# A four-batch recurrent attention kernel: the second batch's decays prepared on ScalarE and TensorE, three normalisations and six weight transfers placed elsewhere

## The chip, the cores and the metric

The kernel runs on one core of one Trainium2 chip. The metric is the device time of one execution in microseconds (us). A profiled execution also gives its span, from the first to the last instruction. Lower is better.

## The reference, cut to what matters

Three layers follow one another. The first is a recurrence with complex decays, over 4 batches of 8 heads, 768 positions and 48 channels:

```python
mag = np.sqrt(a_re * a_re + a_im * a_im)
scale = np.minimum(mag, 0.999) / (mag + 1e-06)
a_re_n, a_im_n = (a_re * scale, a_im * scale)
for t in range(S):
    ...
    S_re, S_im = (new_re + kv, new_im)
    y[:, :, t] = np.einsum('bhd,bhde->bhe', q[:, :, t], S_re)
```

The second is a soft mixture of 8 experts (logits, a softmax over tokens and one over slots, `w1`, relu, `w2`). The third is a dense layer, `relu(x @ w_in)`, squared, times `w_out`. All is float32.

## The kernel before, in words

**Batches and chunks.** The recurrence is computed in chunks of 128 positions, 6 chunks to a batch (`NC`), 24 in all (`n`). For each batch the running products of the decays are needed first. VectorE makes them in a sequence of small steps that it calls the chain: `init_products`, 15 `product_step`s (lines 757, 759 and 763), 3 `block_step`s (770 to 786), `square_sums` (792) for two parts, and four `turn_factors` steps (810 to 827). The work is laid out in passes `p` from 0 to 4. In pass `p` the chain of batch `p` runs beside the six chunks of batch `p-1`; pass 0 has a chain and no chunks. `go(p, x)` runs chain steps up to a share `x` of the pass, by a hand-made table of costs, and `fill(p)` puts one between two dependent operations.

**Preparing a batch's decays.** Before its chain can start, a batch's raw decays (`RAW`, three tiles `t` of 128x768 for each plane, real and imaginary) are normalised. ScalarE squares both planes (`take_squares`, 360 and 361), VectorE adds them (`norm2`, 708), ScalarE takes the root and the overshoot above 0.999 (`root`, 367 and 371), the logarithm (`log_mag`, 376) and the exponential of its negative (`inv_mag`, 382), which is one over the magnitude. VectorE multiplies the two (`excess`, 726), and then both raw planes (`normalise`, 731, 128x1536). Batch 1 is so prepared in pass 0, batch 2 in pass 1, batch 3 in pass 2. The sums are spread over chunks 1 and 2 of the pass, the excesses lie among the turn factors at its end, and the three `normalise` open the next pass. SyncE reloads a raw tile (246) when `an_ready` says that its `normalise` is done.

**From chain to chunk.** At the end of a pass ScalarE takes logarithms of the summed squares (`log_sums`, 402), an exponential for the first chunk (`exponential`, 408), negates parts of the next batch's decays (`sign_planes`, 417 to 420, three operations a tile, nine in all), and then does the exponential for the other five chunks. `init_products` (741) waits for all nine.

**A chunk.** VectorE makes `key_query(n, 0)` (853), `weigh(n)` (835, which waits for the exponential), `key_query(n, 1)` and `build_turn(n)` (865). SyncE spreads the result over partitions with six transfers (`stack`, 265). TensorE then does `scores` (1093), and the outputs of the chunk before (1133, 1136), the next state (1111, 1114), transposes (1162) and logits (1150), with short dummy products between (`keep_busy`, 1079). Its order is fixed. `logits(m)` waits until the state copies of the chunks up to `m + 1` are made:

```python
pe.wait_ge(s_copied, turns(min(m + 2, NT)))
```

ScalarE copies keys (427), states (433), outputs (439), logits (446) and so on, also in a fixed order. Before chunk 18, the first of batch 3, TensorE issues 20 dummy products instead of one.

**Weights.** The experts' weights are 16 tiles of 1536 KB. The first six are loaded by ScalarE's queue in 12 halves (`load_half`, 351): halves 0 to 5 at the head of chunks 0 to 5 of pass 3, halves 6 to 11 within the chunks of pass 4, behind the second key copy. SyncE issues the other ten (280) when the recurrence nears its end.

## Time and profile before

| | |
|---|---|
| Runs, median of 3 | 627.82 us (626.1 to 628.58) |
| Profiled execution | 626.63 us, span 624.9 us |
| Mean granted TensorE clock | 0.974 |
| TensorE busy | 512.4 us, 82% of the span |
| VectorE busy | 401.3 us, 64% |
| ScalarE busy | 351.6 us, 56% |
| GpSimd busy | 138.4 us, 22% |

Pass 0 takes the first 77 us or so, the 24 chunks go on to about 356, the experts to about 400, and the dense layer takes the rest. TensorE has no product from about 16.5 to 77.8 us. The profiled execution outlasts its span by 1.7 us, and is 1.2 us shorter than the median of the runs, within their spread of 2.5 us.

### The profile page before, as it was taken

To read this page: it belongs to the slowest core of one execution; us is meant where nothing else is said; L and a number is where in the kernel's file an instruction comes from. 1 tells how busy PE (TensorE), PEld (TensorE's weight loads), DVE (VectorE), ACT (ScalarE), POOL (GpSimd) and SP (SyncE) were. 2 spreads that over 40 slices of the span, in tenths; PEclk is the share of its full clock that TensorE was granted. 3 is DMA by queue.
4 is the path that set the end of the run, shared out by engine and by line. 5 is a ranking of instruction groups with operands and counts; after the bars stand their busy time and mean duration, and the time that the engine had idled before them with its cause. 6 is when DMAs were issued, how large, how long until landed. Compare 5 with 4: busy or idle time off the path is not lost.

```text
span 624.9 us, 11741 instructions
## 1 busy us (share of the span) xinstructions
PE 512.4 (82%) x4566; PEld 386.1 (62%) x4566; DVE 401.3 (64%) x660; ACT 351.6 (56%) x596; POOL 138.4 (22%) x120
## 2 busy tenths in 40 slices
PE   1000087995999959998999887999999999999997
PEld 1000045774676746776788633478888888888886
DVE  5699999899999999996552150399533333332322
ACT  5746732789577963357334311486555556565553
POOL 7000000000000000000000000066655555555553
PEclk9999987998999979999999998999999999999999
DMA  7400168473647456886877999200101001010101
GB/s 269 131 20 0 30 165 211 109 159 96 194 134 177 92 139 176 205 226 160 235 230 245 422 426 434 97 1 1 52 0 42 10 1 50 2 51 1 51 1 51
DMA packets 40455, 79.59 MB, mean 127 GB/s; under 512 B 7248, under 2 KB 28880, under 8 KB 38864
## 3 DMA queue, kind: packets, MB, share of 16 engines
q1 hardware_dynamic: 38672, 69.41, 37.3%
q10 hardware_dynamic: 1728, 9.44, 4.2%
q8 instruction: 36, 0.59, 0.4%
q14 instruction: 19, 0.16, 0.1%
HBM read 55.12 MB, written 4.72 MB: 96 GB/s over the span
## 4 chain that ended last, share of the span: by engine, by line
PE 63%; DVE 21%; ACT 6%; issue 5%; DMA 3%; SPq 1%; DVEq 0%; ACTq 0%
PE ps L1363 10%; PE ps L1359 10%; PE ps L1360 10%; PE ps L1093 7%; PE ps L1079 4%; PE ps L1333 3%; DVE tt L757 3%; DVE tt L759 3%; DVE big L763 3%; PE ps L1136 2%; PE ps L1133 2%; PE ps L1150 2%; PE ps L1253 2%; DVE big L731 2%; DMA stk<-xout 2%
## 5 line engine op out<-in xcount | busy, mean ns | idle before, releaser
L1058 DVE TENSOR_TENSOR qs<-rs 128x512 f32<-128x512 f32 x96 | 83.1, 865 | 118.4 <-ACT rs L630 118.4
L693 POOL TENSOR_TENSOR hlo<-qs,hhi 128x512 fp32r<-128x512 f32 x96 | 126.1, 1314 | 131.4 <-DVE qs L1058 127.2
L1079 PE MATMUL ps<-ident 128*32 128x512 bf16 x274 | 79.1, 398 | 61.2 <-DVE xout L853 61.2
L1359 PE MATMUL ps<-hhi,who 128*128 128x512 f32 x285 | 111.0, 389 | 0.0
L1360 PE MATMUL ps<-hhi,wlo 128*128 128x512 f32 x285 | 110.9, 389 | 0.0
L630 ACT ACTIVATE rs<-ps 128x512 f32<-128x512 f32 x96 | 57.4, 598 | 82.2 <-PE ps L1333 82.1
L1093 PE MATMUL ps<-stk 112*128 112x224 f32 (+1 forms) x384 | 78.8, 361 | 10.9 <-DMA stk<-xout 10.9
L1093 PEld LDWEIGHTS ps<-stk 112*128 112x128 f32 x384 | 69.9, 199 | 21.7 <-DMA stk<-xout 15.7
L1363 PE MATMUL ps<-hlo,who 128*128 128x512 f32 x285 | 80.5, 391 | 0.1
L685 POOL MEMSET sinz<- 128x768 f32 x1 | 0.7, 737 | 338.3 <-PE ps L1136 338.3
L1079 PEld LDWEIGHTS ps<-ident 128*32 128x32 bf16 x274 | 22.4, 98 | 85.4 <-DVE xout L853 61.5
L634 ACT ACTIVATE hhi<-rs 128x512 fp32r<-128x512 f32 x96 | 60.8, 633 | 3.1
L1363 PEld LDWEIGHTS ps<-hlo,who 128*128 128x128 f32 x285 | 53.2, 188 | 12.1 <-POOL hlo L693 1.3
L1359 PEld LDWEIGHTS ps<-hhi,who 128*128 128x128 f32 x285 | 53.5, 188 | 11.2
L1360 PEld LDWEIGHTS ps<-hhi,wlo 128*128 128x128 f32 x285 | 53.5, 188 | 11.1
L874 DVE TENSOR_TENSOR asb<-ps,mask 128x512 f32<-128x512 f32 x48 | 32.3, 684 | 22.3 <-ACT kts L427 13.8
L853 DVE TENSOR_TENSOR xout<-big,xq 128x768 f32<-128x768 f32 x48 | 45.7, 953 | 0.5
L427 ACT ACTIVATE kts<-ps 128x384 f32<-128x384 f32 x40 | 19.4, 485 | 46.0 <-PE ps L1093 46.0
L1333 PE MATMUL ps<-cst,ust 128*128 128x512 f32 x96 | 37.4, 392 | 0.2 <-DVE ust L1040 0.2
L1136 PE MATMUL ps<-asb,vr 128*48 128x128 f32 x384 | 35.5, 273 | 0.0
L1133 PE MATMUL ps<-stk,st 112*48 112x128 f32 x320 | 31.8, 276 | 0.0
L1150 PE MATMUL ps<-xts,phs 112*32 112x128 f32 x576 | 27.5, 288 | 2.0 <-issue 1.5
(160 smaller groups left out, 816.4 us busy)
## 6 DMA issues: line engine op xcount, KB each, us to landing
stk<-xout SPq DMA_DIRECT2D x144, 128.0 KB, 3.5
wt<-in_w SPq DMA_DIRECT2D x10, 1536.0 KB, 17.8
big<-in_a_all SPq DMA_DIRECT2D x12, 768.0 KB, 5.4
xq<-in_xq SPq DMA_DIRECT2D x24, 384.0 KB, 4.2
wt<-in_w ACTq DMA_DIRECT2D x12, 768.0 KB, 5.7
vr<-in_v_all SPq DMA_DIRECT2D x24, 192.0 KB, 4.3
out<-ost SPq DMA_DIRECT2D x5, 768.0 KB, 3.5
wins<-in_w_in SPq DMA_DIRECT2D x1, 3072.0 KB, 23.2
```

Source lines behind the costliest of these rows:

```text
L630: nc.scalar.activation(rs[:, i % NQS, :], ps[:, i % 2, :], ACT.Relu).then_inc(relu_ready, 1)
L634: nc.scalar.activation(hhi[:, i % NHS, :], rs[:, i % NQS, :], ACT.Square).then_inc(hi_ready, 1)
L693: pool.tensor_tensor(hlo[:, i % NHS, :], qs[:, i % NQS, :], hhi[:, i % NHS, :].bitcast(F32), ALU.subtract).then_inc(lo_ready, 1)
L853: dve.tensor_tensor(o, e, x, ALU.mult).then_inc(kq_ready, 1)
L1058: dve.tensor_tensor(qs[:, i % NQS, :], rs[:, i % NQS, :], rs[:, i % NQS, :], ALU.mult).then_inc(sq_ready, 1)
L1079: nc.tensor.matmul(ps[P - SL:P, bank, :], idb[:, 0:SL], idle, start=True, stop=True)
L1093: last = nc.tensor.matmul(ps[:, h // 2, h % 2 * SK:h % 2 * SK + cols], x[:, 0:CH], x[:, CH:CH + cols], start=True, stop=True)
L1136: last = nc.tensor.matmul(y, vr[:, n % NV, h * D:(h + 1) * D], asb[:, n % 2, h], start=(c == 0), stop=True)
L1333: nc.tensor.matmul(ps[:, i % 2, :], ust[:, f * P:(f + 1) * P], cst[:, t * TW:(t + 1) * TW], start=True, stop=True).then_inc(g_done, 1)
L1359: nc.tensor.matmul(accs[k], wh[k], hi, start=(f == 0), stop=False)
L1360: nc.tensor.matmul(accs[k], wl[k], hi, start=False, stop=False)
L1363: last = nc.tensor.matmul(accs[k], wh[k], lo, start=False, stop=(f == F2B - 1))
```

## The change

In pass 0 ScalarE does the whole preparation of batch 1 in one run, `first_prepare`, before all else. The two additions of the squares become products with the identity in TensorE, accumulated in PSUM and read from there by the root. The product of `excess` becomes a sum of logarithms, ln(overshoot + 1e-6) - ln(magnitude + 1e-6): two products, one with a negated identity (`minus`), read from PSUM by the exponential. VectorE has no `norm2` and no `excess` for batch 1. Its three `normalise` are placed so: the first in chunk slot 4 of pass 0, the second in slot 5, both among the chain steps, the third between `key_query(0, 0)` and `weigh(0)`. The last `normalise` of batch 0 is split in two, the imaginary plane first. GpSimd makes two more constants. In pass 3, `load_half` moves behind the second key copy: halves 0 and 1 in chunk 0 (n = 12), half `c + 1` in chunk `c`. The exponential for the first chunk of batch 3, at n = 16, moves ahead of `copy_state(16)` and `copy_sums`.

```diff
+        def pre_ps(t):
+            return ps[:, PRE[t]:PRE[t] + 2, 0:HP]
+        PRE = [0, 2, 6]
+        minus = asb[:, 0, 0, :]
...
+                if b == 1 and t == DT - 1:
+                    sp.wait_ge(real_ready, 1)
...
+            def first_prepare():
+                for t in range(DT):
+                    take_squares(1, t)
+                for t in range(DT):
+                    act.wait_ge(m2_ready, DT + t + 1)
+                    u = grid(U_ + t * PT, [HP, 2], [1, HP])
+                    nc.scalar.activation(u, pre_ps(t), ACT.Sqrt).then_inc(mag_ready, 1)
+                    overshoot(1, t)
+                for t in range(DT):
+                    log_mag(1, t)
+                    act.wait_ge(over_ready, DT + t + 1)
+                    r = grid(R_ + t * PT, [1, PT])
+                    nc.scalar.activation(r, r, ACT.Ln, bias=eps[:, 0:1]).then_inc(over_log, 1)
+                for t in range(DT):
+                    act.wait_ge(ratio_done, t + 1)
+                    v = grid(V_ + t * PT, [HP, 2], [1, HP])
+                    nc.scalar.activation(v, pre_ps(t), ACT.Exp).then_inc(p_ready, 1)
...
-                    if p == B - 1:
-                        if c == 0:
-                            act.wait_ge(an_ready, DT * B)
-                        load_half(c)
-
-                    if p < B - 1:
+                    if p == 0 and c == 0:
+                        first_prepare()
+                    elif 0 < p < B - 1:
...
+                    if p == B - 1 and c < NC - 1:
+                        if c == 0:
+                            act.wait_ge(an_ready, DT * B)
+                            load_half(0)
+                        load_half(c + 1)
...
                     if p == B - 1 and c == NC - 2:
                         log_sums(p, 0)
                         log_sums(p, 1)
+                        exponential(p, 0, 1)
                     if 0 <= n < NT and has_turn(n):
                         copy_state(n)
...
-                    if p == B - 1 and c == NC - 2:
-                        exponential(p, 0, 1)
...
+            const(pool.memset(minus, 0.0))
+            const(pool.affine_select(out=minus, in_=minus, compare_op=ALU.not_equal, fill=-1.0, base=0, pattern=[[-1, P]],
+                                     channel_multiplier=1))
...
             def normalise(b, t):
                 dve.wait_ge(p_ready, DT * b + t + 1)
+                if b == 0 and t == DT - 1:
+                    for c in (1, 0):
+                        dve.scalar_tensor_tensor(out=grid(PL[0] + c * PF + t * PT, [1, PT]), in0=grid(V_ + t * PT, [1, PT]),
+                                                 scalar=1.0, in1=grid(RAW + c * PF + t * PT, [1, PT]), op0=ALU.subtract,
+                                                 op1=ALU.mult, reverse0=True).then_inc(an_ready if c else real_ready, 1)
+                    return
...
-                if 1 <= p < B:
+                if 2 <= p < B:
                     for t in range(DT):
                         normalise(p, t)
...
+                        if n == 0:
+                            normalise(1, DT - 1)
                         weigh(n)
...
+                    if p == 0 and c >= 4:
+                        normalise(1, c - 4)
...
                         for t in range(DT):
-                            if p == 0 or t == DT - 1:
+                            if p and t == DT - 1:
                                 excess(p + 1, t)
                             one(p)
...
+            def pre_sums(t, from_log):
+                if from_log:
+                    pe.wait_ge(over_log, t + 1)
+                    pe.wait_ge(log_ready, DT + t + 1)
+                else:
+                    pe.wait_ge(squares, DT - 1 + 2 * (t + 1))
+                for h in range(2):
+                    x = t * PT + h * HP
+                    o = ps[:, PRE[t] + h, 0:HP]
+                    nc.tensor.matmul(o, ident[:], grid((R_ if from_log else U_) + x, [1, HP]), start=True, stop=False)
+                    last = nc.tensor.matmul(o, minus if from_log else ident[:], grid(V_ + x, [1, HP]), start=False, stop=True)
+                last.then_inc(ratio_done if from_log else m2_ready, 1)
...
+            for t in range(DT):
+                pre_sums(t, False)
+            for t in range(DT):
+                pre_sums(t, True)
             pe.wait_ge(kq_ready, 1)
             keep_busy(20)
```

## Rows read from the trace of the kernel before

**Rows 1.** The page: busy times, and GB/s moved in 40 slices of the span.

```profile
PE 512.4 (82%) x4566; PEld 386.1 (62%) x4566; DVE 401.3 (64%) x660; ACT 351.6 (56%) x596; POOL 138.4 (22%) x120
...
GB/s 269 131 20 0 30 165 211 109 159 96 194 134 177 92 139 176 205 226 160 235 230 245 422 426 434 97 1 1 52 0 42 10 1 50 2 51 1 51 1 51
```

**Rows 2.** The chain that ended last, pass 0 to 1: start us, us, what.

```profile
71.83 5.00 DVE big L731 x3
```

**Rows 3.** Timeline of the engines, batch 0's last normalise and its first sign operation.

```profile
26.29 1.76 DVE L731 SCALAR_TENSOR_TENSOR big<-big 128x1536 f32<-128x1536 f32 x1
...
28.08 0.52 ACT L417 ACTIVATE big<-big 128x384 f32<-128x384 f32 x1 [1.17 <-DVE big L731]
```

**Rows 4.** Timeline, VectorE: three product steps, a sum between the first two; a block step.

```profile
34.11 0.46 DVE L757 TENSOR_TENSOR tt<-big 128x288 f32<-128x288 f32 x1
...
36.22 0.45 DVE L757 TENSOR_TENSOR tt<-big 128x288 f32<-128x288 f32 x1
...
37.56 0.46 DVE L757 TENSOR_TENSOR tt<-big 128x288 f32<-128x288 f32 x1
...
57.00 0.23 DVE L770 COPY pexp<-big 128x144 f32<-128x144 f32 x1
```

**Rows 5.** Timeline, VectorE: first turn factor and last sum of squares, passes 0 and 3.

```profile
67.56 0.19 DVE L810 TENSOR_TENSOR tu<-a,big 128x30 f32<-128x30 f32 x1
...
71.08 0.75 DVE L792 TENSOR_TENSOR big<-big 128x576 f32<-128x576 f32 x1
...
282.69 0.18 DVE L810 TENSOR_TENSOR tu<-a,big 128x30 f32<-128x30 f32 x1
...
283.98 0.75 DVE L792 TENSOR_TENSOR big<-big 128x576 f32<-128x576 f32 x1
```

**Rows 6.** Timeline, ScalarE and VectorE: preparation's logarithms, and the start of pass 1.

```profile
54.49 2.58 ACT L376 ACTIVATE big<-big,eps 128x768 f32<-128x768 f32 x3
...
77.62 0.55 DVE L835 TENSOR_TENSOR xq<-xq,big 128x384 f32<-128x384 f32 x1
...
78.02 0.52 ACT L420 ACTIVATE big<-big 128x384 f32<-128x384 f32 x1
...
79.95 0.17 DVE L741 COPY a<-big 128x36 f32<-128x36 f32 x1
```

**Rows 7.** Timeline: second key copy of n = 12, stacks 13 and 16, scores 13 and 14.

```profile
235.59 0.48 ACT L427 ACTIVATE kts<-ps 128x384 f32<-128x384 f32 x1
235.79 3.79 SPq L265 DMA_DIRECT2D stk<-xout  x6
242.79 3.29 PE L1093 MATMUL ps<-stk 112*128 112x224 f32 x16 [0.36 <-DMA stk<-xout]
...
253.34 3.29 PE L1093 MATMUL ps<-stk 112*128 112x224 f32 x16 [0.86 <-DMA stk<-xout]
...
265.53 4.57 SPq L265 DMA_DIRECT2D stk<-xout  x6
```

**Rows 8.** Timeline, ScalarE and TensorE at n = 16: state copy, exponential, logits.

```profile
285.36 0.47 ACT L433 ACTIVATE st<-ps 112x384 f32<-112x384 f32 x1
...
285.93 0.75 PE L1150 MATMUL ps<-xts,phs 112*32 112x128 f32 x15 [1.50 <-issue]
...
286.22 1.28 ACT L408 ACT_TABLE_LOAD   x1
...
287.51 0.55 ACT L408 ACTIVATE big<-big 128x384 f32<-128x384 f32 x1
```

**Rows 9.** Timeline, TensorE: scores 0 and 1.

```profile
86.30 4.98 PE L1093 MATMUL ps<-stk 112*128 112x224 f32 x16 [2.56 <-DMA stk<-xout]
...
98.39 6.34 PE L1093 MATMUL ps<-stk 112*128 112x224 f32 x16 [4.21 <-DMA stk<-xout]
```

**Rows 10.** Windows: us, busy of each engine (instructions), PEclk, DMA share, GB/s.

```profile
90.00:91.00 1.00, 1.00 (x4) 0.67 (x2) 1.00 (x3) 0.00 (x0) 0.00 (x0) 0.50 0.00 0
```

**Rows 11.** Timeline, TensorE: the fourth pair of experts.

```profile
378.32 4.18 PE L1253 MATMUL ps<-wt,sinz 128*32 128x512 f32 x24 [5.86 <-issue]
```

More of the change, by code:

```diff
@@ L183, in program @@
         log_ready, inv_ready, p_ready, an_ready = sem("log_ready"), sem("inv_ready"), sem("p_ready"), sem("an_ready")
+        over_log, ratio_done, real_ready = sem("over_log"), sem("ratio_done"), sem("real_ready")
         m_squares, m_log, m_ready, signed = sem("m_squares"), sem("m_log"), sem("m_ready"), sem("signed")
@@ L197, in program @@
         NP = NX // 2
-        NCONST = 18
+        NCONST = 20
         C_INIT = 3
@@ L539, in _ @@
                         load_half(NC + c)
-                    if p < B - 1:
+                    if 0 < p < B - 1:
                         if c == 1:
@@ L568, in _ @@
                     if p < B - 1:
-                        if c == 2:
+                        if p and c == 2:
                             root(p + 1, 2)
-                        elif c == 3:
+                        elif p and c == 3:
                             log_mag(p + 1, 2)
@@ L722, in excess @@
             def excess(b, t):
-                dve.wait_ge(inv_ready, DT * b + t + 1)
+                dve.wait_ge(inv_ready, DT * (b - (b > 1)) + t + 1)
                 dve.wait_ge(over_ready, DT * b + t + 1)
@@ L739, in init_products @@
                 dve.wait_ge(an_ready, DT * (b + 1))
+                dve.wait_ge(real_ready, 1)
                 first = grid(e, [PT, 2 * DT], [2, NC])
@@ L949, in _ @@
                             build_turn(n)
-                    if p < B - 1 and 1 <= c < 3:
-                        if p:
-                            fill(p)
+                    if 0 < p < B - 1 and 1 <= c < 3:
+                        fill(p)
                         norm2(p + 1, c - 1)
@@ L981, in _ @@
                         go(p, hi)
-                    if p < B - 1 and c == 2:
+                    if 0 < p < B - 1 and c == 2:
                         norm2(p + 1, 2)
```

## The prediction

> **What bounds the kernel now.** I read the page first, then the chain of waits from the start to the experts, then the timeline of one engine at a time wherever the chain changes engine. The page says only that no engine is full over the whole span [rows 1]. The chain says who is late in each stage. Up to 90 us it lies on VectorE almost without a break: the chain steps of batch 0, then the three normalisations of batch 1 in a row, 5.00 us [rows 2]. From scores(1) on it lies on TensorE until the end of pass 1, then on ScalarE's signs, then on VectorE again through pass 2 and into pass 3. At scores(14) it goes through the stack transfers back to TensorE [rows 7], and stays there, but for one wait in logits(15) [rows 8], until the experts. There TensorE waits 5.86 us for weights [rows 11]. Those weights come out of a stream that runs at 422 to 434 GB/s in three whole slices [rows 1] and that starts only when chunk 20's outputs are done. So whatever the recurrence gains or loses before that point arrives at the end in full, and the dense layer behind it is not touched.
>
> **The change part by part, pass 0.**
>
> The last normalisation of batch 0 is split. Its 1.76 us for 1536 columns end at 28.05, and the first sign operation starts at 28.08 [rows 3]. A plane alone has 768 columns, for which VectorE takes some 0.95 (an estimate: half of 1.76, and a little for the start of an instruction). The signs start 0.8 us earlier, and the real plane is done before they are. Gain 0.8.
>
> The three sums leave VectorE. Product steps follow each other every 1.34 us (36.22 to 37.56), and the one with a sum in it takes 2.11 (34.11 to 36.22) [rows 4]. That is 0.77 each, 2.3 in all.
>
> The three excesses leave the turn factors. With them the stretch from the first factor to the last sum of squares takes 3.52 us, and in pass 3, where there are none, 1.29 [rows 5]. Gain 2.2. The waits between dependent factors show in the 1.29 already.
>
> Two of the three normalisations are moved ahead of the end of this chain. They cost 5.00/3 = 1.67 each [rows 2], 3.3 in all, and delay it by that. Nothing covers them: VectorE has no idle time there. So the last sum of squares comes 0.8 + 2.3 + 2.2 - 3.3 = 2.0 us earlier, at 69.1 in place of 71.08.
>
> Behind it come two paths. On VectorE all three normalisations lie before init_products both now and then, so it gets there 5.3 us earlier, at 74.6 in place of 79.95. On ScalarE come the logarithm, the table load, the exponential and the nine signs. They end at 78.54 [rows 6], 7.46 after the last sum of squares began, so at 76.5 to 76.6. Today these signs are done 1.4 us before VectorE wants them. After the change VectorE waits 2 us for them. The gain at init_products is 3.3 us and not 5.3: the moved normalisations are no longer in VectorE's way, but they stand before ScalarE's. weigh(0), at 77.62 now [rows 6], gains about 5, and the six transfers of stack 0 with it, but scores(1) hangs on key_query(1), behind init_products. Nothing in passes 1 and 2 is changed, so 3.3 it stays until pass 3.
>
> The new work must be hidden. A float32 product of 224 columns takes 3.29/8 = 0.41 us at full clock and 6.34/8 = 0.79 at half [rows 7, 9], so one of 384 columns 0.7 or 1.4, and the four of a tile 2.8 or 5.4. TensorE is idle there. ScalarE needs 21 operations of 0.86 (2.58/3, [rows 6]) and three table loads of 1.28 [rows 8]. With the first six products at half clock and the tiles one behind the other, the first exponential is done at about 50, the third at 56. VectorE asks for the first one behind the copy at 57.00 [rows 4], which comes 3.1 us earlier, at 54. It is hidden, with 4 us to spare at the first tile and more at the others. GpSimd's two constants and SyncE's extra wait cost nothing: TensorE and the reload of tile 2 are not waiting for anything that late.
>
> **Pass 3, half weights.** Today half 0 goes out at the head of chunk 12. After the change halves 0 and 1, 1536 KB together, go out when the second key copy of n = 12 ends, at 236.07 [rows 7]. The six transfers of stack 13 are issued from 235.79 to 239.58. They will share the DMA engines. The one case before that is like it is stack 16: with one half under way its six took 4.57 us in place of 3.79 [rows 7], 0.78 more. Two halves would be 1.56 more. scores(13) waits for that stack already, by 0.36 us, and TensorE gets 0.86 of slack back before scores(14) [rows 7]. Cost 1.56 - 0.86 = 0.7. The bounds are 0 and the whole transfer at the stream's rate, 1536 KB at 425 GB/s = 3.7, less 0.86, so 2.8. What the move gives is nothing: at the head of a chunk the transfer's 0.3 us delays exponentials that the flips, behind the scores, don't wait for.
>
> The Trainium skill says it more generally ("DMA: Bandwidth & Descriptors", section "Issuing engines are not separate DMA queues"): transfers started by different engines run on the same 16 DMA engines and interleave. The 4.57 us row agrees. It speaks against this part of the change.
>
> **Pass 3, the exponential.** It moves ahead of copy_state(16). It brings a table load, 1.28, and 0.55 for itself [rows 8]. The copy starts 1.83 later than at 285.36. logits(15) starts at 285.93, right after that copy, having waited 1.50 [rows 8]. From there TensorE has no gap up to scores(18): the 20 dummy products are issued in any case. So TensorE loses 1.83. VectorE gets weigh(18) 0.8 earlier, but the stack of chunk 18 wasn't what scores(18) waited for. Cost 1.8, with bounds of 0 (if scores(18) had slack that I don't see) and 1.8.
>
> The Trainium skill gives a higher price ("ScalarE: Activation LUTs", section "What ACT_TABLE_LOAD costs"): about 1.28 us for the load and 1.38 for a drain. By that the copy would be 3.2 late. Here the load at 286.22 ends at 287.50 and the exponential starts at 287.51 [rows 8], so the measurement leaves no room for the drain and 1.83 stands.
>
> **The clock.** TensorE's idle time in front of logits(15) grows from 1.50 to 3.3 us. After 1.50 the products are at full speed [rows 8]. After 2.56 scores(0) began so, and then fell to a granted clock of 0.50, which is 1.2 GHz, and took 4.98 in place of 3.29 [rows 9, 10]. After 4.21 scores(1) took 6.34 [rows 9]. 3.3 lies nearer to 2.56, so I take 4.98 - 3.29 = 1.7. The bounds are 0 and 3.05. All later work is TensorE's, so nothing hides it.
>
> **The sum.** -3.3 + 0.7 + 1.8 + 1.7 = +0.9 us. Without the clock's part it is -0.8. The profiled execution took 626.63, the median is 627.82; I put the sum on the middle, 627.2, and get 628.1 us.
>
> **Rivals.**
>
> *The costs of pass 3 stay away.* The six stack transfers win against the halves, and logits(15) or scores(18) has slack. Then -3.3, 624.5 by the median. If scores(1) also found TensorE at full clock, up to 3 more. For it: the stack's landings are short however busy the engines are. Against it: the 1.50 us wait in logits(15) ends exactly with the copy. Chance 0.22, most of it just past the border to faster.
>
> *TensorE cools at scores(13) too.* This is the rival on the slow side. The late stack 13 makes TensorE's 0.36 us of waiting 1.9 or more. It decides if the wait passes some 2.5 us, the shortest that was followed by a fall [rows 9]. Price: stack 2.8 in place of 0.7, and another 1.7 to 3.05. -3.3 + 2.8 + 1.8 + 1.7 + 1.7 = +4.7, 632. Chance 0.15.
>
> *The preparation is late.* If TensorE stays at half clock in all its tiles, and it pauses between sums and logarithms, the first exponential comes at 58 in place of 50, VectorE waits 4 us there, and ScalarE, still in the preparation, starts the squares for the chain's end late, 2.6 more. The gain of pass 0 turns into a loss of 3: some +7 in all, 635. The longest burst at half speed here is the 6.34 us of scores(1) [rows 9]; with bursts like that the first exponential comes at 53, still in time. So 0.05.
>
> *Pass 0 gives less.* If the signs or the first normalisation lag for a reason that no row shows, the front gain is 1 to 2, and the result +2 to +3. Chance 0.08. The forecast, with or without the clock's fall, has 0.50.
>
> **How the numbers follow.** A change of 0.5%, 3.1 us, is about what a measurement of this kernel can tell from none. The forecast's case runs from -0.8 to +2.3 and so lies within it; so does the weak pass 0. The first rival gives most of "faster", the second and third "slower". Faster 0.20, same 0.61, slower 0.19. The range goes from 624.0, the first rival with a little more, to 631.5, just short of the second: it leaves out some 0.2.
>
> **What would show it.** init_products of batch 1 at about 76.7, with VectorE idle 1.5 to 2 us before it for ScalarE's signs; if it comes at 75, the signs aren't the limit. The first moved normalisation without a wait. Scores(1) 3.3 us earlier than 98.39, scores(13) only some 2 earlier than 242.79, and its wait on the stack longer than 0.36. TensorE's wait in logits(15) at 3.3 us and the granted clock at 0.50 soon after; if the clock holds, the result is 1.7 better. The experts' wait near 5.9 as now: if it shrinks, part of what the recurrence lost or gained was taken up by the stream of weights, and my rule that it arrives in full is wrong. A much faster kernel would mean that pass 3 does not cost what I say.

## The result: 0.9% slower, and the profile after

The changed kernel took 633.19 us (median of 6 runs, 627.48 to 636.99), the kernel before 626.96 on the same chips. The ratio is 1.0086, with a 95% interval of 1.0054 to 1.0118. One of the changed kernel's six, 636.99, counts as a slow execution, and the ratio leaves it out. The prediction was 628.1 with a range to 631.5, and gave "slower" 0.19. It was wrong.

The profiled execution of the changed kernel took 627.48 us, the shortest of the six. Its trace shows each mechanism, but it has fewer of the losses than the median run has. A second profile, of the same kernel under the label e4_after_again (634.21 us), is read beside it.

From the page of the changed kernel: TensorE's busy time, its granted clock, the bytes moved, and the group of all scores products. These answer to [rows 1]:

```profile
PE 536.2 (86%) x4614; PEld 400.0 (64%) x4614; DVE 396.3 (63%) x655; ACT 353.9 (57%) x599; POOL 138.8 (22%) x122
...
PEclk9688578997999968999999989999999999999999
...
GB/s 268 144 8 0 71 166 169 176 93 189 167 124 141 70 120 267 171 190 168 185 243 216 420 424 437 147 2 1 52 1 37 15 0 51 1 52 0 52 0 52
...
L1157 PE MATMUL ps<-stk 112*128 112x224 f32 (+1 forms) x384 | 81.0, 368 | 16.3 <-DMA stk<-xout 16.3
```

The last line is the one to read: TensorE waited 16.3 us for stacks in front of its scores. In the kernel before, the same group waited 10.9 us:

```profile
L1093 PE MATMUL ps<-stk 112*128 112x224 f32 (+1 forms) x384 | 78.8, 361 | 10.9 <-DMA stk<-xout 10.9
```

Of the 5.4 us more, 1.7 lie before scores(0) and scores(1), where TensorE is now ready earlier, and 3.0 before scores(12) to scores(16), where they are a loss.

Timeline of the changed kernel, pass 0 and the start of pass 1, on VectorE, ScalarE and TensorE. It answers to [rows 3, 5, 6, 9]:

```profile
25.91 1.83 DVE L771 SCALAR_TENSOR_TENSOR big<-big 128x768 f32<-128x768 f32 x2
26.91 0.52 ACT L448 ACTIVATE big<-big 128x384 f32<-128x384 f32 x1 [0.37 <-DVE big L771]
...
49.62 0.81 ACT L398 ACTIVATE big<-ps 128x768 f32<-128x768 f32 x1
...
53.75 1.75 DVE L775 SCALAR_TENSOR_TENSOR big<-big 128x1536 f32<-128x1536 f32 x1
...
68.66 0.75 DVE L837 TENSOR_TENSOR big<-big 128x576 f32<-128x576 f32 x1
...
76.16 0.18 DVE L786 COPY a<-big 128x36 f32<-128x36 f32 x1 [1.39 <-ACT big L451]
...
83.39 6.03 PE L1157 MATMUL ps<-stk 112*128 112x224 f32 x16 [6.12 <-DMA stk<-xout]
...
94.64 4.98 PE L1157 MATMUL ps<-stk 112*128 112x224 f32 x16 [2.32 <-DMA stk<-xout]
```

The preparation is hidden: the first exponential is done at 50.4, and the normalisation that needs it starts at 53.75 without a wait. The last sum of squares comes at 68.66, init_products at 76.16 after 1.39 us of waiting for ScalarE's signs. scores(1) is 3.75 us earlier than in [rows 9].

Timeline of the changed kernel, pass 3, on all queues. It answers to [rows 7, 8]:

```profile
230.97 3.79 SPq L276 DMA_DIRECT2D stk<-xout  x6
...
231.98 3.13 ACTq L362 DMA_DIRECT2D wt<-in_w  x2
...
235.21 0.60 ACT L470 ACTIVATE xts<-ps 128x512 f32<-128x512 f32 x1 [3.00 <-issue]
...
241.99 4.98 PE L1157 MATMUL ps<-stk 112*128 112x224 f32 x16 [2.77 <-DMA stk<-xout]
...
287.77 0.54 ACT L439 ACTIVATE big<-big 128x384 f32<-128x384 f32 x1
...
288.22 0.47 ACT L464 ACTIVATE st<-ps 112x384 f32<-112x384 f32 x1
```

And the chain of waits in the same passes: the pieces in which a stack lands or logits(15) waits.

```profile
234.15 7.79 DMA stk<-xout
...
269.16 7.25 DMA stk<-xout
...
285.80 2.99 issue
```

A stack is six transfers, and a DMA piece runs from the start of the last of its six issues to the landing. So measured, stack 13 takes 7.8 us; TensorE waits 2.77 us for it, and scores(13) takes 4.98. In the kernel before the same takes 3.8 (the last issue starts at 238.98 and ends at 239.58, and scores(13) follows the landing at 242.79, [rows 7]). Stack 16 takes 7.25, where it took 4.3. The state copy, behind the exponential, makes logits(15) wait 2.99 us in place of 1.50.

How far ahead or behind the recurrence is, in us against the kernel before, at the start of some scores and at the fourth pair of expert products:

| kernel | scores 2 | 12 | 13 | 14 | 16 | 18 | experts |
|---|---|---|---|---|---|---|---|
| changed, first profile | -5.1 | -4.6 | -0.8 | -0.1 | +1.5 | +2.9 | +2.2 |
| changed, second profile | -4.1 | -3.5 | +0.3 | +1.0 | +3.8 | +6.9 | +6.0 |
| e1_front_only | -4.1 | -3.6 | -2.9 | -3.1 | -3.1 | -3.1 | -4.2 |
| e2_halves_only | -0.7 | -0.2 | +4.4 | +6.6 | +7.3 | +6.8 | +7.4 |
| e3_exp_only | 0.0 | +0.3 | +0.5 | -0.2 | +0.5 | +3.9 | +4.8 |

So pass 0 gives, stack 13 takes it back, and what follows makes it a loss: stacks 15 and 16, for which TensorE now waits too, from scores(14) to scores(16) 1.5 us in the first profile and 2.8 in the second, and then logits(15), 1.4 and 3.0 up to scores(18).

### The profile page after: what moved, and what is told of

It is laid out like the page before. It is cut to its first block, busy times and chain, and to the rows that moved or that the text cites. A ratio compares the mean times of both kernels' runs of the same rounds, so it can differ in the third digit from the quotient of the medians.

```text
span 625.7 us, 11840 instructions
## 1 busy us (share of the span) xinstructions
PE 536.2 (86%) x4614; PEld 400.0 (64%) x4614; DVE 396.3 (63%) x655; ACT 353.9 (57%) x599; POOL 138.8 (22%) x122
## 4 chain that ended last, share of the span: by engine, by line
PE 60%; DVE 18%; ACT 7%; DMA 6%; issue 4%; SPq 3%; ACTq 0%; DVEq 0%
PE ps L1431 10%; PE ps L1427 10%; PE ps L1428 10%; PE ps L1157 7%; DMA stk<-xout 5%; PE ps L1128 4%; PE ps L1401 3%; SPq L276 3%; DVE tt L802 2%; DVE big L808 2%; DVE tt L804 2%; PE ps L1200 2%; PE ps L1321 2%; PE ps L1197 2%; PE ps L1343 2%
## 5 line engine op out<-in xcount | busy, mean ns | idle before, releaser
L1128 PE MATMUL ps<-ident 128*32 128x512 bf16 x274 | 81.7, 409 | 15.8 <-DVE xout L898 15.8
L1157 PE MATMUL ps<-stk 112*128 112x224 f32 (+1 forms) x384 | 81.0, 368 | 16.3 <-DMA stk<-xout 16.3
L1157 PEld LDWEIGHTS ps<-stk 112*128 112x128 f32 x384 | 71.9, 205 | 27.9 <-DMA stk<-xout 22.4
```

The source lines that it names most:

```text
L1128: nc.tensor.matmul(ps[P - SL:P, bank, :], idb[:, 0:SL], idle, start=True, stop=True)
L1157: last = nc.tensor.matmul(ps[:, h // 2, h % 2 * SK:h % 2 * SK + cols], x[:, 0:CH], x[:, CH:CH + cols], start=True, stop=True)
```

## The experiments

"Before" is the kernel before, timed beside it on the same chip.

| kernel | median us (lowest to highest) | before | ratio, 95% interval |
|---|---|---|---|
| e1_front_only | 625.77 (622.89 to 627.77) | 627.09 | 0.9972 (0.9948 to 0.9997) |
| e2_halves_only | 633.98 (632.76 to 634.44) | 627.09 | 1.0105 (1.0083 to 1.0127) |
| e3_exp_only | 632.26 (631.92 to 633.56) | 627.09 | 1.0085 (1.0065 to 1.0104) |
| e4_after_again | 631.12 (628.27 to 635.98) | 627.09 | 1.0071 (1.0033 to 1.0108) |
| e5_no_halves | 626.53 (625.39 to 628.8) | 627.36 | 0.9987 (0.9962 to 1.0011) |
| e6_halves_warm | 631.7 (629.63 to 633.67) | 627.36 | 1.0067 (1.0046 to 1.0088) |
| e7_exp_warm | 628.84 (626.35 to 631.66) | 627.36 | 1.0027 (1.0004 to 1.0051) |
| e8_front_warm | 622.38 (618.67 to 623.05) | 627.36 | 0.9917 (0.9885 to 0.995) |
| e9_one_half | 630.4 (626.91 to 632.57) | 626.68 | 1.0057 (1.0037 to 1.0078) |
| e10_norms_late | 621.82 (620.48 to 624.76) | 626.68 | 0.9931 (0.9909 to 0.9952) |
| e11_after_warm | 630.99 (628.56 to 634.58) | 626.68 | 1.0081 (1.0058 to 1.0104) |
| e12_best | 619.16 (617.69 to 621.3) | 626.68 | 0.9883 (0.9863 to 0.9903) |
| e13_first_two | 632.44 (631.32 to 635.33) | 626.82 | 1.0092 (1.007 to 1.0114) |
| e14_two_at_head | 626.93 (623.19 to 629.03) | 626.82 | 1.0001 (0.998 to 1.0022) |

### Each part alone

**e1_front_only** is the changed kernel with both edits of pass 3 undone.

> Pass 0 as changed, pass 3 as before: the half weights at the heads of the chunks, the exponential behind copy_sums. Theory A (all of the loss lies in pass 3, most of it in half weights that meet the stack of chunk 13): scores(12) stays some 4.6 us earlier than before, scores(18) too, and the time is 3 to 5 us below before, ratio 0.992 to 0.995, with no more scatter than before. Rival B (the front costs time in executions other than the profiled one, by TensorE's clock or a late preparation): the time is no better than before, and scatters like the changed kernel's 627 to 637.

The recurrence is 3.1 us ahead from scores(14) on, where 3.3 was predicted, and init_products starts at 76.16. The runs give 0.28% (0.03 to 0.52), 1.8 us (0.2 to 3.3), where 3 to 5 were expected.

**e2_halves_only** is the kernel before with this edit, made within each chunk behind the second key copy:

```diff
-                    if p == B - 1:
-                        if c == 0:
-                            act.wait_ge(an_ready, DT * B)
-                        load_half(c)
...
+                    if p == B - 1 and c < NC - 1:
+                        if c == 0:
+                            act.wait_ge(an_ready, DT * B)
+                            load_half(0)
+                        load_half(c + 1)
```

> The kernel before with the six half weights of pass 3 moved, nothing else. Theory A: stack 13 lands some 4 us late, scores(13) with it, and the loss at scores(17) is 4 to 5 us; the time is 4 to 9 us above before, and scatters more, as the landing depends on how the two queues interleave. Rival B: within 1 us of before. A third view, that only the pair of halves after the front's shift collides, expects 0 to 1 too.

Chain of waits of this kernel at stack 13, from the start of its last issue:

```profile
239.06 8.09 DMA stk<-xout
```

Its timeline of TensorE there:

```profile
247.19 6.34 PE L1093 MATMUL ps<-stk 112*128 112x224 f32 x16 [4.26 <-DMA stk<-xout]
```

Its windows (us, busy time of TensorE, of its weight load, of VectorE, ScalarE and GpSimd, then the granted clock, the DMA share and GB/s):

```profile
244.00:246.00 2.00, 0.00 (x0) 0.00 (x0) 2.00 (x5) 0.00 (x0) 0.00 (x0) 1.00 1.12 174
246.00:248.00 2.00, 0.81 (x2) 0.77 (x3) 2.00 (x5) 0.00 (x0) 0.00 (x0) 0.72 1.02 294
248.00:250.00 2.00, 2.00 (x7) 1.75 (x7) 0.00 (x1) 0.00 (x0) 0.00 (x0) 0.50 0.77 139
```

The six issues took 4.24 us in place of 3.79, hardly more. From the start of the last one to the landing it took 8.09 in place of 3.8, 4.3 more. TensorE waited 4.26, was granted half its clock, and scores(13) took 6.34 in place of 3.29. With 0.7 predicted for two halves, the whole cost was 6.6 us (5.2 to 8.0).

**e3_exp_only** is the kernel before with the exponential of chunk 18 moved ahead of copy_state(16):

```diff
                         log_sums(p, 0)
                         log_sums(p, 1)
+                        exponential(p, 0, 1)
...
-                    if p == B - 1 and c == NC - 2:
-                        exponential(p, 0, 1)
```

> The kernel before with only the exponential at n = 16 ahead of copy_state. By the prediction TensorE waits 3.3 us in logits(15) in place of 1.5, the time is 1.8 us above before, and 3.5 if the clock falls. The rival that scores(18) had slack expects 0.

The timeline of TensorE at logits(15) in this kernel, against 0.75 and 1.50 in [rows 8]:

```profile
288.33 1.29 PE L1149 MATMUL ps<-xts,phs 112*32 112x128 f32 x15 [3.37 <-issue]
```

Its windows:

```profile
286.00:288.00 2.00, 0.00 (x0) 0.00 (x0) 0.27 (x2) 1.97 (x4) 0.00 (x0) 1.00 0.14 8
288.00:290.00 2.00, 1.67 (x26) 1.50 (x27) 1.77 (x3) 0.98 (x3) 0.00 (x0) 0.53 0.10 9
```

The wait is 3.37, predicted 3.3, and the clock falls right behind it. scores(17) is 3.9 later, 3.4 of it since scores(16), predicted 3.5. The runs say 5.3 us (4.1 to 6.5). The trace shows where the rest lies: scores(21), in pass 4, waited for its stack.

```profile
329.81 3.29 PE L1092 MATMUL ps<-stk 112*128 112x224 f32 x16 [1.00 <-DMA stk<-xout]
```

In the kernel before it had no wait. Here stack 21 took 7.7 us to land and there 5.4. At scores(23) the lag is 5.0 us, at the first product of the dense layer 5.3.

**e4_after_again** is the changed kernel once more, for a second trace.

> The changed kernel as it is, for another look at one execution. Theory A: in an execution of 632 to 634 us the extra 5 us over the profiled one of 627.5 lie in later landings of stacks 13 to 16, and the front is the same to 0.5 us. Rival B: they lie before scores(12). A third view: they lie in the experts, whose weights wait was 3.2 us there.

Its chain of waits:

```profile
270.41 8.38 DMA stk<-xout
```

and its timeline of TensorE at logits(15):

```profile
291.16 1.19 PE L1214 MATMUL ps<-xts,phs 112*32 112x128 f32 x15 [2.99 <-issue]
```

Both differ from the first profile, in the same program. Stack 16 landed in 8.38 us in place of 7.25, after issues that were 1.1 later. And the same wait of 2.99 us was followed by products at half clock, where in the first profile they had stayed at 0.75. From scores(14) to scores(18) the first profile lost 2.9 us, the second 5.8. At the first product of the dense layer the second profile is 6.7 us behind the first: 1.2 of it from before scores(12), 2.9 from this stretch, and 3.1 from behind scores(23), less 0.4 won in between. So the theory that the late stacks make all of it holds for less than half.

**e5_no_halves** keeps the front and the exponential and puts the halves back at the heads.

> The changed kernel with the half weights put back at the heads of the chunks; the new preparation in pass 0 and the moved exponential stay. By the single parts so far (front alone -1.3 by the medians and -3.1 in its trace up to the experts, exponential alone +5.2) the two add to +2 to +4, so 629 to 631 us. Additive theory: scores(13) at 239.9, logits(15) with a wait of 3.4 us and a granted clock of 0.50 behind it, scores(17) at 288.7 (that is 3.9 later than in the front-only kernel). Rival: the two parts interfere (another state of the DMA engines or of the clock at logits(15)), then scores(17) lies more than 1 us from 288.7.

Timeline of TensorE at logits(15):

```profile
284.23 0.75 PE L1213 MATMUL ps<-xts,phs 112*32 112x128 f32 x15 [3.35 <-issue]
```

scores(17) starts at 287.27, 1.4 us earlier than the sum of the parts, 288.7: the rival's sign. But 0.4 of it were there at scores(16), and TensorE's first products in logits(15) were still at full speed, 0.75 us; the clock fell only behind them, and stretched scores(17) to 2.52 in place of 2.05. From scores(16) to scores(18) the loss is 3.5 us, in e3 3.4. So up to there the parts do add, and the trace gives no sign that one disturbs the other. At scores(18) the recurrence is 0.1 us ahead of the kernel before, and the runs are 0.8 us faster (2.4 faster to 0.7 slower), where 2 to 4 slower was expected. The runs are also closer together, 625.4 to 628.8, where those of the changed kernel lie 7.7 to 9.5 us apart. Against the changed kernel, then, the halves alone make 5 to 6 us of the loss. The wide scatter goes with them here, but not with them alone: e2 has the same halves, and its four runs lie 1.7 us apart.

### Where and how many halves

**e9_one_half** moves the halves as in e2, but one per chunk (`load_half(c)` behind the second key copy of chunk `c`).

> The kernel before with every half weight moved behind the second key copy, but one per chunk: half c in chunk c, so that half 0 and half 1 don't go out together. It tells doubling from place. Doubling theory: stack 13 lands 4 us late because 1536 KB are in flight with it; with 768 KB it is like stack 16 of the kernel before, some 0.8 us late, less than needed to cool TensorE, so scores(14) lies about 0.5 to 1 us later and the time is 628 (ratio 1.001). Place theory: any half that goes out just as a stack is issued costs its landing 3 to 4 us, and then every chunk with a half loses, or the first at least: scores(14) some 4 to 7 us later and the time 632 or more.

Chain of waits of this kernel at stack 13:

```profile
237.62 6.50 DMA stk<-xout
```

Timeline of TensorE:

```profile
244.16 4.98 PE L1092 MATMUL ps<-stk 112*128 112x224 f32 x16 [2.62 <-DMA stk<-xout]
```

The landing took 6.50, so even one half costs 2.7 us there, and a wait of 2.62 was followed by half the clock. The time rose by 3.6 us (2.3 to 4.9). The doubling theory is refuted: with 768 KB the cost is far from 0.8. The place theory has the sign right and the size too high: it expected 632 or more, and scores(14) 4 to 7 us later, where the loss from scores(12) to scores(14) was 3.2.

**e13_first_two** moves halves 0 and 1 together and leaves halves 2 to 5 at the heads.

```diff
+                    if p == B - 1 and c == 0:
+                        act.wait_ge(an_ready, DT * B)
+                        load_half(0)
+                        load_half(1)
```

> The kernel before with halves 0 and 1 moved together behind the second key copy of chunk 0, and halves 2 to 5 left at the heads of their chunks. It asks whether the 6.6 us of the halves-only run come from the first collision alone. If so: scores(13) waits 4 us for stack 13 and the whole takes 633.5 to 634 like the halves-only run. Rival: the other four halves, each sent within a chunk and so against its own stack, cost as well (and make the changed kernel's runs scatter); then the time is 630 to 632, below the halves-only run by more than 1.5 us.

Chain of waits at stack 13, and then the timeline of TensorE:

```profile
239.98 7.93 DMA stk<-xout
```

```profile
247.96 4.85 PE L1095 MATMUL ps<-stk 112*128 112x224 f32 x16 [4.09 <-DMA stk<-xout]
```

5.8 us (4.4 to 7.1) come from the first collision alone. At scores(14) it is 5.8 behind (0.8 of that from before scores(12)), and it stays so to the end of the recurrence. By the runs the other four halves add 0.8 in e2, which the intervals don't tell from nothing: there TensorE is already so late that the late stacks 15 to 17 (6.6 to 7.0 us from the start of the last issue, before 3.8 to 4.3) are hidden but for 0.53 us. In the changed kernel they are not.

**e14_two_at_head** sends the same two halves together, at the old place.

> The kernel before with halves 0 and 1 sent together at the head of chunk 0, the old place, and halves 2 to 5 as before. It asks whether doubling costs anything by itself. Place theory: at the head no stack is being issued for 5 us, 1536 KB at 425 GB/s take 3.7 us and are through before stack 13 is under way; scores(13) waits about as now and the time is 627 (ratio 1.000). Rival, doubling: stack 13 is late by 1 us or more and TensorE cools in front of scores(13): 629 to 632.

Timeline of ScalarE's and SyncE's queues and of TensorE:

```profile
229.28 0.92 ACTq L351 DMA_DIRECT2D wt<-in_w  x2
...
234.58 4.17 SPq L265 DMA_DIRECT2D stk<-xout  x6
...
241.78 3.29 PE L1095 MATMUL ps<-stk 112*128 112x224 f32 x16
```

Nothing is lost: 1.0001. The halves go out 5.3 us before the stack's first issue, and scores(13) starts without a wait. It is the place that costs: there the second half adds to it (3.6 us in e9, 5.8 in e13), here it adds nothing.

### TensorE's clock

Each of these fills a wait of TensorE with dummy products, so that the late transfer or copy stays and most of the idle time goes.

**e6_halves_warm** is e2 with 19 dummies in place of one before scores(13).

> The kernel before with the half weights moved (as in the halves-only run), and 19 dummy products in place of one before scores(13), so that TensorE is busy for about 4 of the 4.26 us in which it waits for stack 13. Theory: of the 6.6 us that the moved halves cost at scores(14), about 3.6 are the late landing of stack 13 and 3.05 the clock that falls in the wait; so with dummies scores(13) still starts at 247.2, takes 3.29 us in place of 6.34, and the whole takes about 3 us less than 633.98: 631. Rival: the clock does not hang on the idle time (the memory traffic or the power of the transfers lowers it), then scores(13) takes 5 to 6.3 us as before and the time stays at 634.

```profile
245.58 3.29 PE L1093 MATMUL ps<-stk 112*128 112x224 f32 x16 [1.72 <-DMA stk<-xout]
```

That is TensorE's timeline: it waited 1.72 us, and scores(13) had full speed. From scores(12) to scores(16) this kernel lost 4.8 us, e2 7.5. The ratio fell from 1.0105 to 1.0067. So about 2.5 us of the halves' cost is the clock, and the rest the transfer.

**e7_exp_warm** is e3 with `keep_busy(12)` before logits(15).

> The kernel before with the exponential moved (as in the exponential-only run), and 12 dummy products directly before logits(15), in the 3.37 us in which TensorE waits there. Theory: of the 3.9 us lost at scores(17), 1.8 are the later state copy and 1.6 to 2 the clock that falls in the wait; with dummies the clock holds, logits(15) takes 0.75 us, scores(17) comes about 2 us earlier than 291.7 (289.7), and the whole takes 630.3 in place of 632.3. Rival: the exponential costs all of it by the order of ScalarE's work alone; then scores(17) stays at 291.5 or so and the time at 632.

Timeline of TensorE:

```profile
284.20 2.76 PE L1078 MATMUL ps<-ident 128*32 128x512 bf16 x12
287.63 0.75 PE L1149 MATMUL ps<-xts,phs 112*32 112x128 f32 x15 [0.67 <-issue]
```

From scores(16) to scores(17) the loss is 1.85 us, in e3 3.37. The first is the exponential and its table load, 0.55 + 1.28, as predicted. The difference, 1.5, is the clock, predicted 1.7. The time fell to 1.7 us over the kernel before (0.3 to 3.2).

**e8_front_warm** is e1 with 40 dummies before scores(0) and 22 before scores(1).

> The front part alone (pass 3 as before) with more dummy products where TensorE waits at the start: 40 in place of 20 before scores(0), 22 in place of 6 before scores(1). If TensorE's clock is what stretches scores(0) to 4.98 and scores(1) to 6.03 us, both take 3.29 us, scores(0) is not on the path (scores(1) waits for its stack anyway), and scores(2) comes 2.7 us earlier, at 104.3 in place of 106.98. From there the chain lies on TensorE to the end of pass 1, so the whole takes 2 to 3 us less than the front alone: 623. Rival: VectorE's work is what sets the pace of the first chunks; then scores(2) comes earlier but a later scores waits for its stack, and the time stays at 625.8.

```profile
90.23 4.92 PE L1128 MATMUL ps<-ident 128*32 128x512 bf16 x22
95.08 3.29 PE L1157 MATMUL ps<-stk 112*128 112x224 f32 x16
```

TensorE's timeline: no wait is left before scores(1), which takes 3.29 in place of 6.03. scores(2) comes at 105.47, 1.5 earlier than in e1 (scores(1) itself is 0.5 later; the dummies end just as it starts). In the whole it is 5.2 us faster than the kernel before (3.1 to 7.2). Two things did not come as expected: scores(0) still waited 2.99 us and took 4.98, and later scores waited for their stacks, as the rival says, so that from scores(14) on this trace is only 0.5 us ahead of e1's. At the first product of the dense layer it is 1.0 ahead, and by the ratios 3.4; two traces do not show where the rest is won.

**e11_after_warm** is the changed kernel with the dummies of e6, e7 and e8.

> The changed kernel with dummy products wherever TensorE was seen to cool: 40 before scores(0), 22 before scores(1), 19 before scores(13), 12 before logits(15). By the parts measured: front -3.1 and another -1.5 to -2.7 for the warm start, halves +4.8 without the clock, exponential +1.8, so +0.8 to +2 by the traces and 628 to 629 us; the spread of the runs (627.5 to 637 for the changed kernel) should shrink to that of the kernel before. Rival: the changed kernel's loss is not the clock but the transfers alone, in which case the time stays above 631 and the spread stays.

TensorE's timeline at scores(13), and the windows around it:

```profile
242.36 4.97 PE L1157 MATMUL ps<-stk 112*128 112x224 f32 x16 [1.86 <-DMA stk<-xout]
```

```profile
240.00:242.00 2.00, 0.51 (x3) 0.01 (x1) 2.00 (x4) 0.00 (x0) 0.00 (x0) 1.00 1.08 208
242.00:244.00 2.00, 1.64 (x7) 1.60 (x8) 1.03 (x3) 0.00 (x0) 0.00 (x0) 0.86 1.08 302
244.00:246.00 2.00, 2.00 (x7) 1.78 (x7) 0.69 (x2) 0.49 (x1) 0.00 (x0) 0.50 1.14 175
```

Here a wait of 1.86 us did cost the clock. Against e8 this kernel is 0.5 us ahead at scores(12), 3.9 behind at scores(14) and 5.8 at scores(17), where the exponential costs 1.85; by the medians it is 8.6 us slower than e8, by the ratios 10.3. The expectation of 628 to 629 failed. The rival's "above 631" was missed by a hair, and the runs still lie 6 us apart. The ratio, 1.0081, can't be told from the changed kernel's: the dummies took next to nothing of its loss, and at scores(13), where the trace loses most, they did not keep the clock.

### Toward a faster kernel

**e10_norms_late** is e1 with the two moved normalisations put back at the opening of pass 1, with the third still between key_query(0, 0) and weigh(0).

```diff
-                if 2 <= p < B:
-                    for t in range(DT):
+                if 1 <= p < B:
+                    for t in range(DT - (p == 1)):
                         normalise(p, t)
...
-                    if p == 0 and c >= 4:
-                        normalise(1, c - 4)
```

> The front part alone, but with the first two normalisations of batch 1 not among the chain steps of pass 0 but at the opening of pass 1, ahead of key_query(0, 0). The prediction said that those two stand before ScalarE's signs, so that VectorE waits for ScalarE. Theory: the last sum of squares then comes 3.3 us earlier (65.3 in place of 68.66), the signs follow the normalisations tile by tile, VectorE has no wait at init_products, which comes 1.4 us earlier (74.8 in place of 76.16), scores(1) likewise: 1.4 us less in the whole, 624.4. Rival: the signs are now late behind the last normalisation, or ScalarE's exponential and thereby weigh(0) holds VectorE, and nothing is gained: 625.8.

Timeline of VectorE and ScalarE:

```profile
65.72 0.75 DVE L837 TENSOR_TENSOR big<-big 128x576 f32<-128x576 f32 x1
66.39 3.42 DVE L775 SCALAR_TENSOR_TENSOR big<-big 128x1536 f32<-128x1536 f32 x2
...
72.38 0.53 ACT L448 ACTIVATE big<-big 128x384 f32<-128x384 f32 x1 [0.28 <-DVE big L775]
...
74.59 0.18 DVE L786 COPY a<-big 128x36 f32<-128x36 f32 x1
```

The last sum of squares is 2.9 us earlier than in e1, the signs wait 0.28 us at one place, and init_products comes 1.57 earlier, without a wait. The ratio is 0.9931, 4.3 us faster than the kernel before, about 2.6 better than e1.

**e12_best** joins e8 and e10 and adds 18 dummies ahead of the fourth pair of expert products.

> A candidate for the fastest: the front part with its warm start, the first two normalisations at the opening of pass 1 as in the run beside it, pass 3 as before, and 18 dummy products in TensorE's wait of 5.9 us for weights before the fourth pair of expert products, which then took 4.1 us at the lowered clock where 2.78 is the time at full clock. Expected: 622.4 less 1.4 for the normalisations less 1.3 for the experts, 619.7; each of the two may give nothing, then 621 to 622.4.

Timeline of TensorE at the fourth pair, against [rows 11]:

```profile
371.86 0.63 PE L1319 MATMUL ps<-wt,sinz 128*32 128x512 f32 x3
372.05 0.38 PE L1126 MATMUL ps<-ident 128*32 128x512 bf16 x1
372.26 2.74 PE L1319 MATMUL ps<-wt,sinz 128*32 128x512 f32 x21
```

The pair takes 3 us where it took 4.18, and starts 6.5 earlier. 619.16 us, 1.17% (0.97 to 1.37) under the kernel before, is the fastest found.

## Why the prediction was wrong

**Pass 0 was right in its mechanism.** Every step came out close: the first sign 1.17 us earlier (0.8 predicted), the last sum of squares at 68.66 (69.1), the signs as the limit at init_products with a wait of 1.39 (2), init_products at 76.16 (76.7), the preparation hidden with the first exponential done at 50.4 (50). In sum -3.1 at scores(14) for -3.3. By the runs of e1 it is 1.8 us (0.2 to 3.3), whose edge the 3.3 just touches. The statement that the moved normalisations stand before ScalarE's signs was tested by e10: back at the old place they give 1.57 us more.

**The halves' price is the step that failed.** The prediction took "0.78 more" per half from [rows 7] and said "Two halves would be 1.56 more." That row is the time in which six transfers are *issued*. What TensorE waits for is their *landing*, which has no term in the sum. Issuing grew from 3.79 to 4.24 us in e2; from the start of the last issue to the landing it grew from 3.8 to 8.09. Moreover the half beside stack 16 had gone out 1.8 us before the stack's first issue, and that stack landed after 4.3 us, hardly late: it was not the case that the change makes. That case stood elsewhere in the kernel before, in pass 4, where halves 6 to 11 already go out behind the second key copy. Timeline of SyncE's and ScalarE's queues at stack 21, and the landings of its six transfers:

```profile
314.18 4.53 SPq L265 DMA_DIRECT2D stk<-xout  x6
318.69 0.34 ACTq L351 DMA_DIRECT2D wt<-in_w  x1
...
DMA to landing us min/median/max: 3.2/3.5/5.4
```

Stacks 19, 20 and 21 landed 4.8, 5.1 and 5.4 us after the start of their last issue (22 and 23, with halves near them as well, 3.1 and 3.3). Nobody waited for them there.

The measured price of the halves alone is 6.6 us: 4.26 us of wait in place of 0.36, and the clock. In the changed kernel both profiles lose 4.5 us from scores(12) to scores(14), 1.7 of it the clock at scores(13) (e1, without the halves, loses 0.5 on the same stretch: scores(12) ran partly at the lower clock in all three), and then the 1.5 and 2.8 us at stacks 15 and 16, for which the prediction had nothing: it priced one stack of the five that have a half beside them. The stated upper bound was 1536 KB at the stream's full rate, 3.7 us of later landing, less 0.86. Stack 13 landed 3.9 to 4.4 us later than before, and e9 shows the same with one half: 768 KB, 1.8 us at that rate, made the landing 2.7 us later. Why a landing is delayed by more than the bytes is open. The rule cited from the Trainium skill ("DMA: Bandwidth & Descriptors", section "Issuing engines are not separate DMA queues") spoke against this edit, and e2, e9 and e13 agree with it.

**The rival that held was "TensorE cools at scores(13) too"**, at 0.15, with its 4.7 and 632 us. Its price at this place, 2.8 + 1.7, is the 4.5 us measured, or 4.0 without what e1 loses too. Its condition, a wait past 2.5 us, was met: 2.77 and 2.60 us in the changed kernel, 4.26 in e2, 2.62 in e9, each with the clock at 0.50 behind it. As a rule the condition is too narrow: in e11 a wait of 1.86 us was followed by the same.

**The exponential was right in its parts.** 1.85 us against 1.83 for the later copy (e7), 1.5 against 1.7 for the clock (e3 less e7). By the times e3 costs 5.3 and not 3.5, though, while with the front before it the exponential costs 0.9 over e1 by the ratios. The single parts' times don't add: -1.8 + 6.6 + 5.3 is 10, the changed kernel lost 5.4. Front and exponential together (e5, -0.8) and the halves (6.6) do add: 5.8. The odd one is e3: its trace shows 1.9 us that are not at logits(15): 0.5 before scores(16), 1.1 at stack 21 and 0.3 in the experts. The load at [rows 8] has no drain behind it, as the prediction read.

**"At the end in full" was too strong.** The prediction named the sign, a shorter wait before the experts' fourth pair. It is 3.23 us in the first profile of the changed kernel and 3.16 in e1, in place of 5.86, though e4's is 4.99. The lead and the lag arrive at the experts, but there TensorE's wait for weights is followed by products at either clock: 5.34 us in e1, 2.78 in the first profile of the changed kernel, for the same pair. So a lag of 2.2 at that pair is 0.8 at the first product of the dense layer, and a lead of 4.2 in e1 is 2.6. e12's dummies keep the clock up there.

**What stays open.** The changed kernel's runs lie 7.7 to 9.5 us apart. Its two profiles differ in stack 16's landing, in whether the clock falls at logits(15), and in the experts' clock, which are causes that the traces show; why one execution meets them and another does not was not settled. Nor was why stack 21 landed late in e3: one trace shows it, and a half went out beside it there as in the kernel before.

## What to carry to other kernels

A transfer's price to others is read from the time between issue and landing, and from a place where somebody waits for it; the queue's issue time says little. Bulk loads belong where the small transfers on the critical path are not in flight: the same two halves cost nothing 5 us ahead of a stack and 5.8 us beside it. When a producer that waits on two engines in turn is to be made earlier, ask which of the two is last: here moving work ahead of one engine's end delayed the other, and leaving it in place was worth 1.6 us more by the traces.

## What the runs showed of the hardware

One transfer of 768 KB, issued while six of 128 KB were being issued by another queue, took the last of these from 3.8 us between its issue and its landing to 6.5 (e9); two of 768 KB took it to 7.7 to 8.2 (the changed kernel, e2, e6, e11, e13). The bytes would account for 1.8 and 3.7 us at the 425 GB/s of [rows 1], and the delays are 2.7 and 3.9 to 4.4.

Issuing two loads on ScalarE's queue can hold the engine. In all three traces of the changed front with moved halves (both profiles of the changed kernel, e11) the two issues took 3.0 to 3.3 us, 2.4 to 2.8 of it the first, and the next copy waited 2.9 to 3.2. In e2, e6 and e13 the same two issues took 0.8 to 1.0 together. What holds the first one was not found.

The length of a wait alone does not say whether TensorE's granted clock falls. 1.72 us left it at full speed (e6) and 1.86 did not (e11), both before scores(13); 2.99 us before logits(15) did in one execution and did not in another of the same program. By that the same change cost 1.85 us at one place in e7 and 3.4 in e3.
